# Expert blocks of 272, 328 or 384 columns instead of 288, 344 or 400, with three tiles of rows each

## The edit

The three widths fall by 16 columns each. An expert block now has 384 rows, three tiles of 128, wherever it had 512: in the load of its rows, in the transposes, in ScalarE's and VectorE's passes over PSUM, in the store, and in the zeros written behind an expert's rows. The block counts and the choice of width are worked out at run time as before, from the new constants. The dense part keeps its 512 columns. The diff, cut to its core:

```diff
-NARROW, MIDDLE, WIDE = 288, 344, 400
+NARROW, MIDDLE, WIDE = 272, 328, 384
 STEP = MIDDLE - NARROW
...
-    BUCKET = N + T3
+    ROW_TILES = 3
+    ROWS = ROW_TILES * P
+    BUCKET = N + ROWS
...
-    EARLY_ROWS = 3 * P
+    EARLY_ROWS = ROWS
-    ZEROED = 7 * P
-    assert NARROW + T3 <= ZEROED
+    ZEROED = 6 * P
+    assert WIDE <= ROWS and NARROW + ROWS <= ZEROED
...
# fill_behind: the rows of zeros written behind each expert's rows
-                pool.dma_start(rows_dram[bass.ds(tokens + e * BUCKET, T3), :].rearrange("(t p) d -> p t d", p=P),
-                               zeros[:, :].unsqueeze(1).to_broadcast([P, T3 // P, DM])).then_inc(fills, 16)
+                pool.dma_start(rows_dram[bass.ds(tokens + e * BUCKET, ROWS), :].rearrange("(t p) d -> p t d", p=P),
+                               zeros[:, :].unsqueeze(1).to_broadcast([P, ROW_TILES, DM])).then_inc(fills, 16)
...
# load_rows, and the load of the second block alike
-                pool.dma_start(x_in[:, :, :], rows_dram[bass.ds(row, T3), :].rearrange("(t p) d -> p t d", p=P)).then_inc(rows_loaded, 16)
+                pool.dma_start(x_in[:, 0:ROW_TILES, :], rows_dram[bass.ds(row, ROWS), :].rearrange("(t p) d -> p t d", p=P)).then_inc(rows_loaded, 16)
...
# ScalarE: rows, relu, store
-                    act.activation(xs_hi[:, kk, :], mid[kk][:, :], ACT.Copy).then_inc(hi_made, 1)
+                    act.activation(xs_hi[:, kk, 0:ROWS], mid[kk][:, 0:ROWS], ACT.Copy).then_inc(hi_made, 1)
...
-                act.activation(h_hi[f % 4][:, :], mid[f % 4][:, :], ACT.Relu).then_inc(hi_made, 1)
+                act.activation(h_hi[f % 4][:, 0:ROWS], mid[f % 4][:, 0:ROWS], ACT.Relu).then_inc(hi_made, 1)
...
-                act.dma_start(y_dram[:, :, bass.ds(within, T3)], y_out[:, :, :]).then_inc(y_stored, 16)
+                act.dma_start(y_dram[:, :, bass.ds(within, ROWS)], y_out[:, :, 0:ROWS]).then_inc(y_stored, 16)
...
# VectorE: rows and relu (the low halves) and evacuate have 0:ROWS in the same way
...
# TensorE: transpose_rows
-                    for t in range(T3 // P):
+                    for t in range(ROW_TILES):
                         last = pe.transpose(mid[kk][:, t * P:(t + 1) * P], x_in[:, t, kk * P:(kk + 1) * P], ident[:, :])
```

More of the change, by code:

```diff
@@ L423, in _ @@
             pool.wait_ge(hi_made, KC + FC + 1)
-            pool.dma_start(x_in[:, :, :], rows_dram[bass.ds(first_row, T3), :].rearrange("(t p) d -> p t d", p=P)).then_inc(rows_loaded, 16)
+            pool.dma_start(x_in[:, 0:ROW_TILES, :], rows_dram[bass.ds(first_row, ROWS), :].rearrange("(t p) d -> p t d", p=P)).then_inc(rows_loaded, 16)
             pool.wait_ge(rows_loaded, 32)
@@ L619, in store @@
                 for d in range(KC // 2):
-                    last = act.activation(y_out[:, d, :], acc[d][:, :], ACT.Copy)
+                    last = act.activation(y_out[:, d, 0:ROWS], acc[d][:, 0:ROWS], ACT.Copy)
                 last.then_inc(y_act, 1)
@@ L916, in rows @@
                     dve.wait_ge(hi_made, b12 + (kk + 1 + hi_before))
-                    dve.tensor_tensor(xs_lo[:, kk, :], mid[kk][:, :], xs_hi[:, kk, :].bitcast(F32), ALU.subtract).then_inc(mid_split, 1)
+                    dve.tensor_tensor(xs_lo[:, kk, 0:ROWS], mid[kk][:, 0:ROWS], xs_hi[:, kk, 0:ROWS].bitcast(F32), ALU.subtract).then_inc(mid_split, 1)
             def relu(b12, f):
                 dve.wait_ge(hi_made, b12 + (KC + f + 1 + hi_before))
-                dve.scalar_tensor_tensor(h_lo[f % 4][:, :], mid[f % 4][:, :], 0.0, h_hi[f % 4][:, :].bitcast(F32),
+                dve.scalar_tensor_tensor(h_lo[f % 4][:, 0:ROWS], mid[f % 4][:, 0:ROWS], 0.0, h_hi[f % 4][:, 0:ROWS].bitcast(F32),
                                          ALU.max, ALU.subtract).then_inc(mid_split, 1)
@@ L927, in evacuate @@
                 for d in range(KC // 2, KC):
-                    last = dve.tensor_copy(y_out[:, d, :], acc[d][:, :])
+                    last = dve.tensor_copy(y_out[:, d, 0:ROWS], acc[d][:, 0:ROWS])
                 last.then_inc(y_dve, 1)
```

## The computation

```python
def _attn_ref(q, k, v):                     # q, k, v: (8, 8, 576, 64)
    ...                                     # softmax attention inside chunks of 64
def _moe_ref(x, w_gate, w_output_gate, w1, w2):   # x (4608, 512), E = 8, F = 1024
    logits = x @ w_gate
    e_idx = np.argmax(logits, axis=1)
    ...
    for e in range(E):
        mask = e_idx == e
        ...
        h = np.maximum(x[mask] @ w1[e], 0.0)
        ye = h @ w2[e]
        out[mask] = gate_w[mask, None] * eom[mask, e, None] * ye
def _moe2_ref(x, w_in, w_out):              # 512 -> 2048 -> 512
    h = x @ w_in
    g = np.where(h > 0.0, h, alpha * (np.exp(np.minimum(h, 0.0)) - 1.0))
    return (g @ w_out).astype(np.float32)
def reference(**kwargs):
    attn_out = _attn_ref(...)               # rearranged to (4608, 512)
    x = _moe_ref(x=x, **moe_kwargs)
    return _moe2_ref(x=x, **moe2_kwargs)
```

## The kernel as it stood

| what | value |
|---|---|
| median of 3 runs | 1397.02 us (1395.58 to 1397.33) |
| the profiled execution, its own time | 1398.55 us |
| span of its profile | 1397.1 us |
| TensorE matmul busy | 1357.6 us, 97% of the span |
| VectorE busy | 602.7 us, 43% |
| ScalarE busy | 459.8 us, 33% |
| chain of work that ended last | PE 93%, DMA 2%, issue 2% |
| x_in<-rows_dram, y_dram<-y_out | 13 each of 1024 KB |

### Its profile

The page is one execution under the profiler, slowest core; times in us unless marked ns, Lnnn a source line. Parts: engine busy times, 40 slices in busy tenths (PEclk is TensorE's granted clock), DMA queues, the critical chain, the costliest instruction groups (busy, mean ns, idle before and its releaser), DMA issues.

```text
span 1397.1 us, 25123 instructions
## 1 busy us (share of the span) xinstructions
PE 1357.6 (97%) x9396; PEld 1209.6 (87%) x9397; DVE 602.7 (43%) x1099; ACT 459.8 (33%) x804; POOL 161.8 (12%) x263
## 2 busy tenths in 40 slices
PE   5999899999999999999999999999999999999996
PEld 5999799999999999988888888888888888888885
DVE  4677656344535444453433334333343333433332
ACT  2667445243434333332222222222222222222221
POOL 1345310000000000056100101001010010100101
PEclk8999999999999999999999999999999999999998
DMA  7897767344536434320200101001010010100000
GB/s 268 257 332 282 253 229 263 128 140 160 180 120 226 164 105 150 128 91 1 61 1 0 60 0 60 0 0 60 0 60 0 0 60 0 60 0 0 30 0 30
DMA packets 46293, 138.39 MB, mean 99 GB/s; under 512 B 6640, under 2 KB 7152, under 8 KB 46256
## 3 DMA queue, kind: packets, MB, share of 16 engines
q1 hardware_dynamic: 17760, 60.86, 13.2%
q0 software_dynamic: 15920, 53.26, 10.9%
q10 hardware_dynamic: 12576, 23.81, 5.1%
HBM read 94.31 MB, written 43.34 MB: 99 GB/s over the span
## 4 chain that ended last, share of the span: by engine, by line
PE 93%; DMA 2%; issue 2%; DVE 1%; ACT 1%; POOL 1%; ACTq 0%; SPq 0%; DVEq 0%; POOLq 0%
PE psum L1200 28%; PE psum L1202 28%; PE psum L1201 28%; PE psum L1210 2%; PE psum L1134 2%; PE psum L1104 1%; PE psum L1085 1%; PE psum L1096 1%; PE psum L1118 1%; DMA rows_dram<-x_tok,bucket_u 0%; DMA stage<-in_w_stream 0%; ACT wa_hi L496 0%; DMA qk<-in_qk_t 0%; DMA x_in<-rows_dram 0%; PE psum L1147 0%
## 5 line engine op out<-in xcount | busy, mean ns | idle before, releaser
L702 ACT ACTIVATE elu<-psum 128x512 f32<-128x512 f32 x144 | 86.1, 598 | 551.4 <-PE psum L1202 551.4
L985 DVE TENSOR_SCALAR elu<-elu 128x512 f32<-128x512 f32 x144 | 62.6, 435 | 468.1 <-ACT elu L702 468.1
L1200 PE MATMUL psum<-wa_hi,h_hi 128*128 128x512 f32 x576 | 225.2, 391 | 0.0
L1202 PE MATMUL psum<-wa_hi,h_lo 128*128 128x512 f32 x576 | 224.3, 389 | 0.0
L1201 PE MATMUL psum<-wa_lo,h_hi 128*128 128x512 f32 x576 | 224.2, 389 | 0.0
L1200 PE MATMUL psum<-xs_hi,wb_hi 128*128 128x512 f32 x576 | 224.1, 389 | 0.0
L1202 PE MATMUL psum<-xs_hi,wb_lo 128*128 128x512 f32 x576 | 224.1, 389 | 0.0
L1201 PE MATMUL psum<-xs_lo,wb_hi 128*128 128x512 f32 x576 | 224.1, 389 | 0.0
L1200 PE MATMUL psum<-h_hi,wa_hi 128*128 128x288 f32 (+2 forms) x448 | 144.6, 323 | 6.0 <-ACT ranks L512 3.0
L1200 PE MATMUL psum<-xs_hi,wa_hi 128*128 128x288 f32 (+2 forms) x448 | 143.1, 319 | 1.7 <-issue 1.1
L1201 PE MATMUL psum<-h_lo,wa_hi 128*128 128x288 f32 (+2 forms) x448 | 143.0, 319 | 0.0
(11 more groups left out here) (186 smaller groups left out, 1848.2 us busy)
## 6 DMA issues: line engine op xcount, KB each, us to landing
stage<-in_w_stream SPq DMA_DIRECT2D x80, 512.0 KB, 3.6
qk<-in_qk_t SPq DMA_DIRECT2D x36, 512.0 KB, 5.9
x_in<-rows_dram POOLq DMA_DIRECT2D x13, 1024.0 KB, 6.0
y_dram<-y_out ACTq DMA_DIRECT2D x13, 1024.0 KB, 6.2
v_in<-in_v ACTq DMA_DIRECT2D x36, 260.0 KB, 5.3
rows_dram<-zeros POOLq DMA_DIRECT2D x8, 1024.0 KB, 5.9
x_in<-y_dram POOLq DMA_DIRECT2D x8, 1024.0 KB, 5.8
rows_dram<-zeros POOLq DMA_DIRECT2D x1, 1792.0 KB, 15.3
```

Source lines behind the costliest of these rows:

```text
L702: act.activation(elu_e[f % 2], mid[f % 4][:, :], ACT.Exp).then_inc(e_made, 1)
L985: dve.tensor_scalar(elu_e[f % 2], elu_e[f % 2], 1.0, -1.0, ALU.min, ALU.add).then_inc(t_made, 1)
L1200: pe.matmul(dst, a[0], b[0], start=first, stop=False)
L1202: return pe.matmul(dst, a[1], b[0], start=False, stop=last)
```

## Forecast, written ahead of the run

The prediction took TensorE to bound the expert stage, through matmul columns and transposes. From 1397 us it took 6.7 for transposes and 1.3 for the first block, and added 2 for the widths: 1391 us, range 1383 to 1404.

## On the chip

Run time stayed within half a per cent, down by 0.49%.

| what | before | after |
|---|---|---|
| median of 5 runs | 1397.33 us (1395.58 to 1398.27) | 1389.98 us (1389.66 to 1391.36) |
| ratio to before | | 0.9951 (0.9940 to 0.9961) |
| the profiled execution | 1398.55 us, span 1397.1 us | 1390.43 us, span 1389.0 us |

The changed kernel is 0.5% faster, 7.35 us by the medians; timed once more it had 1391.05 us beside 1397.1 us, a ratio of 0.9948 (0.9936 to 0.9961).

A forecast was written before the change was run, and what follows sets the result against it.

The forecast's parts named there:

- the main term, the transposes: TensorE in the expert blocks: each set falls from 16 to 12, 56 of 224 at 0.119 us, saving 6.7 us.
- 1.3 us for the first block: Expert 0's first block loses 16 columns of width, counted as certain, saving up to 1.3 us.
- narrower blocks must hold the same 4608 rows: Expert blocks: old ones hold 4816, fourteen each 16 narrower would hold 4592, so some expert must step up.
- the one that may need a third block: Expert 2: above 768 rows it needs one more block, about 4 us with its transposes.
- The strongest way to the other side: Expert 5's single 400-column block holds over 384 rows, splits into two of 272: 14 us, about 1405 us; 16 chances in 56.
- 64 leading ones: Matmul counts per block used to infer the old widths: six blocks of 400, two of 344, six of 288 columns.
- I count 2 us of net loss: Expert block widths: column savings and step-ups cancel on average, some 5 us either way; with expert 2's possible block, 2 us lost.
- ScalarE and VectorE passes shrink ..., so I count nothing: Passes fall from 512 to 384 columns, but TensorE waits little for them, so no gain was counted.

## Looking back

### Why the prediction was right, and what in it was wrong

The forecast was 1391 us (1383 to 1404), the median 1389.98 us. The side was right and so was the main term, the transposes. That the sum came so close is luck in part: the terms were 6.7 us of transposes, 1.3 us for the first block and 2 us of loss by the widths, 6.0 us in all. By the means of the profiles, the stretch of the expert blocks behind the early one (from its first transposes to the first dense product; called the block stretch below) gave 2.7 us where the sum had 4.7 us, the early block 0.8 us where it had 1.3 us, and some 3 us came from the start of the kernel, for which it had no term.

**The main cause of the gain is that the fourth tile of transposes is gone.** With it put back into the changed kernel, and nothing else, the time was 1397.86 us, 1.0011 of the kernel before, against 0.9951 and 0.9948 without it; TensorE's busy time in the block stretch rose by 6.61 us. The prediction took 6.7 us for 56 fewer transposes at 0.119 us, from the busy time of their records, of which the last in each set runs on beside the next matmul. What happened is 15 sets of 12 instead of 14 of 16, 44 fewer at 0.109 us (1.75 and 1.31 us a set), or 4.8 us net: fifteen sets save 0.44 us each, 6.6 us, and the fifteenth set had not been there before, 1.75 us.

**Columns and blocks.** The prediction argued that narrower blocks must hold the same 4608 rows, so that the columns would not fall much: 4816 before, 4808 after. It named expert 2 as the one that may need a third block, and it did; this cost 16 columns. The second block of expert 0 paid 40 columns and experts 6 and 7 paid 24 each; experts 3 and 4 saved 32 each, experts 1 and 5 and the early block 16 each. The strongest way to the other side, a split of expert 5's single block, did not happen: its rows fit in 384. (The prediction counted blocks by "64 leading ones"; the rows that it names hold 32 matmuls of each block, and its counts of blocks are right.)

**The step that was mis-sized is "I count 2 us of net loss" for the widths.** With the widths alone the kernel took 1402.64 us, 5.6 us over the kernel before, and its block stretch grew by 8.0 us: 4.2 us of work for the fifteenth block, and 3.8 us of idle time on TensorE. The prediction had the first part roughly (about 4 us for a third block of expert 2, and 2 us once it was weighed by its chance), and not the second. During the last block of an expert the next expert's weight pieces (nine of 512 KB) must be loaded and split. Behind the early block, expert 0 had one block (328 columns), then expert 1 had one of 272 columns, which lasts 25.4 us; there, and in the first block of expert 2 (272 columns, 400 before), TensorE idled 5.5 us between 200 and 260 us, where it had idled 1.9 us before. That the shorter blocks leave the stream too little time fits this and was not tested apart.

**"ScalarE and VectorE passes shrink ..., so I count nothing" was wrong in what it looked at.** It asked whether TensorE waited for those engines before, and it did little (3.2 us idle in 427 us). But with the new widths alone the wait was 7.05 us, and with everything at three tiles except the transposes it was 2.0 us. With the new widths and short splitting passes it was 5.4 us, and the stretch 1.3 us shorter than with the widths alone (433.7 for 435.0 us), which is within its spread. The remaining 3.8 us to the changed kernel with four transposes per group (429.9 us) go with the smaller transfers (768 instead of 1024 KB for each block in and out, and the zeros), the distance between the buckets and the shorter output copies together; which of these it was is not shown. Each of these stretches was profiled once. The Trainium skill, "DMA: Bandwidth & Descriptors", section "Issuing engines are not separate DMA queues", says that transfers issued by different engines run on the same 16 DMA engines and interleave. The case fits that: the block stretch had a DMA share of 0.50 with large transfers and 0.45 with small ones, and between 200 and 330 us three loads of weights stood in the chain in both profiles with the large ones and the new widths, and none to two in the five profiles with the small ones. It does not single out the transfers.

In one line, the block stretch goes from 427.0 us by + 8.0 (widths) - 1.3 (short passes) - 3.8 (smaller transfers, buckets and copies) - 5.5 (transposes) to 424.4 us, the mean of four profiles. These are differences from kernel to kernel along the way, so that they add up proves nothing. The busy times can be compared without them: with four transposes in the changed kernel TensorE was busy for 427.86 us of the stretch and with the widths alone 427.95 us, so short passes and small transfers took idle time away and no work.

**The early block.** The prediction gave up to 1.3 us for its 16 columns. From its own transposes (the early ones) to those of the next block it took 37.4, 37.6 and 38.1 us in three profiles with 288 columns and 36.7 to 37.0 us in seven with 272, some 0.8 us less by the means.

**What the prediction had no term for, and what stays open, is the start.** Behind the early transposes the profiles with the new widths and three tiles took 1258.7 to 1260.3 us and those with the old widths and tiles 1262.6 to 1263.5 us, 3.4 us less by the means. The medians differ by 6.05 and 7.35 us, so some 2.6 to 3.9 us lie ahead of the early transposes, roughly half of the gain. The edits there are the first write of zeros and the distance between the buckets. No run changed the distance alone, but the profiles show no sign of it: with seven tiles written, the early transposes began at 133.8 to 134.4 us with the old distance and at 134.0 us with the new one. TensorE waits at about 23 us, and its clock is then granted at the lower level, 1.2 GHz, for a while. The runs do not agree on the write:

| kernel, and its first write of zeros | wait at 23 us | early transposes | time |
|---|---|---|---|
| before, 1792 KB | 4.2 us | 134.4 us | 1397.3, 1397.1 us |
| before, 1536 KB and the rest at 41 us | 3.6 | 130.1 | 1396.31 |
| before, 1536 KB and the rest at 160 us | 3.9 | 134.4 | 1396.43 |
| changed, 1536 KB | 3.4, 3.4 | 130.3, 131.4 | 1389.98, 1391.05 |
| changed, 1792 KB | 4.2 | 134.0 | 1394.67 |
| changed, 3072 KB | 3.1 | 132.7 | 1393.03 |

Seven tiles in the changed kernel cost 3.6 to 4.7 us, but the same tile taken out of the kernel before gave 0.7 us twice, and the largest write had the shortest wait. In the profiles, waits of up to 3.6 us go with early transposes at 130.1 to 132.7 us, waits of 3.9 us or more with 133.8 to 134.4 us. How long the clock stayed low behind the wait goes with the start more closely: about 7 us low with early transposes at 130.1 and 130.3 us, 10 us with 131.3 to 132.7 us, 14 us or more with 133.8 to 134.4 us; 7 us at half the clock are 3.5 us of work. The mean granted clock recorded with each timed run, to 0.001, was 0.9893 on average in 55 runs of the kernel before and 0.9900 in ten of the changed kernel; 0.0007 of 1397 us is 1 us, so by this estimate the clock accounts for about 1 us of the gain, and the rest ahead of the early transposes stays open. With the seven-tile write in the changed kernel it was 0.9885, which is 2 us. That the smaller write makes the wait or the slow start shorter in general is not shown.

### What to carry to other kernels

Where work is cut into blocks of a few sizes by counts from the data, a smaller block size saves little in the sum, since the rows are the same; what it can add is a block, and each one costs a fixed amount here (1.8 us over its columns and 1.3 to 1.75 us of transposes). The gain among the blocks lay in what the smaller size allowed elsewhere: padding to three tiles instead of four in everything that is sized by tiles. Shorter blocks can also raise the rate at which the next weights are wanted, so ask of an idle engine or transfer not only whether it is waited for now, but whether it will be.

### What the runs showed of the hardware

An additional block of 192 matmuls took about 1.8 us beyond its columns: 4.2 us more busy time with the widths alone, less 1.75 us for its transposes and 0.6 us for the 8 columns more behind the early block (4536 for 4528). That is about 9.5 ns for each matmul that does not depend on its width; from the gaps between sets of transposes, (25.38 - 1.31) / 192 = 125.4 ns for 272 columns, it is 125.4 - 272/2.4 = 12 ns, waits included. The Trainium skill, "TensorE: Matmul & The Clock Gate", section "Wait — 56ns, not 53.3ns?", gives N / 2.4 GHz plus about 2.5 ns for matmuls back to back; here, with 32-bit operands and a weight load before each, the measured cost is several times that, and the measurement decides.

The start of the kernel differs from one execution to the next. TensorE idled 3.1 to 4.7 us at about 23 us in every profile, with a DMA share of 0.78 to 1.03 from 24 to 28 us, and its granted clock was then at the lower level, 1.2 GHz, until 33 to 41 us. It was low once more during the early block, for 7 to 10 us: in the windows of the kernel before from about 150 to 157 us, in those of the changed kernel in two pieces between 136 and 154 us. The early transposes began at 130.1 to 134.4 us, a range of 4 us that is as large as the effect studied. A single profile of such a start could not carry a conclusion: the kernel before with the tile moved to 41 us had the fastest start of all and was 0.7 us faster in the timed runs, with an interval that holds no change.
